# Bias stage by distance: one window per distance, read backwards and forwards, stored as shifted runs and loaded with a skewed stride

## The chip, the cores and the metric

The kernel runs on one core of one Trainium2 chip. The metric is the device time of the whole kernel in microseconds, the median of its runs; lower is better. Engines are named PE (TensorE), PEld (its weight loads), DVE (VectorE), ACT (ScalarE), POOL (GpSimd) and SP (SyncE, which here only issues DMAs).

## The reference

Three stages follow each other: attention with a learned relative bias, a mixture of eight experts, and a last network of three first layers and a maximum. Only the first one's bias is touched by the change:

```python
scores = (q @ k.T) / sqrt(64)                     # 4 batches, 8 heads, 576 x 576
rel = pos[:, None] - pos[None, :]
psi_rel = log1p(abs(rel))                         # depends on |i - j| alone
psi_i = log1p(maximum(pos[:, None], 1))           # depends on the row i alone
x = (psi_rel / psi_i)[..., None]
bias = maximum(x @ w1 + b1, 0) @ w2               # 1 -> 32 hidden -> 8 heads
scores = scores + bias.transpose(2, 0, 1)         # then softmax, @ v
```

So `bias[i, h, j]` is, for a row i, a function of the distance |i - j|. The bias is the same for all four batches.

## The kernel before

**The bias stage** (`bias_stage`, L60 to L176) makes the table `bias_table[i, h, j]` of 576 x 8 x 576 floats in DRAM before the attention begins. It has 36 steps of 16 rows. The 128 partitions hold 4 rows x 32 hidden units, and a step has 4 such groups of rows, called q here. For each group one instruction computes the hidden layer over all 576 columns j (a "window"): its input is a slice of a table of log-distances, `both`, that slides with the row (L94 to L96). The tables come in by one DMA (L99), 1148 + 144 columns wide.

- DVE makes three of the four windows (`tensor_scalar`, multiply and maximum, L124), ACT the fourth (`activation` with Relu, L140). The DVE form leaves out the first layer's bias; what is missing is a constant, `base`, that is added when the sums are copied out.
- PE multiplies each window by a block-diagonal `w2` (128 x 32), two halves of 288 columns, each group into its own 32 partitions of PSUM: 8 matmuls a step (L171). The profile counts two records for each, so 16. Three sets of banks take turns.
- ACT copies the sums of a step to `staged` (L147), 128 partitions (16 rows x 8 heads) x 576, and SP stores them (L105). `hid` and `staged` have three buffers each: DVE and ACT wait on `summed` before they write a buffer of `hid`, PE on `evacuated` before it writes a bank, ACT on `stored` before it writes a buffer of `staged`.

**What else is issued between the steps.** SP loads identity, keys and queries of the first unit ahead of step 0, those of the second unit behind step 4 (eight DMAs, L344 and L345), the values behind steps 20 and 22 (L379, L381), and the bias tiles of head 0 behind steps 9, 17, 25, 33 and 35: for each it first waits until the stores of the rows have landed (L481), then issues two loads (L452, L453, or L456 for the last). PE turns keys and queries behind step `TURN_AT` = 8, the remainder behind `TURN_LAST_AT` = 16; ACT copies them behind steps `NEAR_AT` = (10, 11) (L874, L876); DVE makes their remainders behind steps `REST_AT` = (13, 14) (L754, L755) and the last rows behind `LAST_AT` = 19 (L763, L765). Behind step 33 PE issues the first scores of the attention; behind step 35 DVE adds the first bias (L744). All of these orders are written out by hand, each engine in its own program order.

**The attention** (L676 on) then runs over 8 heads x 2 pairs of batches. For each tile of 128 rows PE makes scores (L592), DVE adds the bias and takes the maximum (L744), ACT the exponential (L854), PE turns the probabilities (L632) and multiplies by the values (L617). The bias tiles of the next head are loaded by SP as soon as DVE is done with the tile of this one (L461). The experts follow at about 360 us of the span.

The lines that matter most:

```python
last = nc.vector.tensor_scalar(hid[:, s % RING, q, :], window(u), scale[:, u:u + 1], nb1[:], ALU.mult, ALU.max)
...
sp.wait_ge(evacuated, s + 1)
sp.dma_start(rows_per_step[s], staged[:, s % RING, :]).then_inc(stored[s % RING], 16)
...
for a in range(2):
    for q in range(G):
        last = nc.tensor.matmul(banks(s)[q * HIDDEN:(q + 1) * HIDDEN, a, 0:HALF], w2bd[:],
                                hid[:, s % RING, q, a * HALF:(a + 1) * HALF], start=True, stop=True)
```

Of the kernel before, what the change touches and what calls it, by code (L numbers as in the profile page):

```python
# [56 lines left out]


def bias_stage(nc, sb, sem, w1, b1, w2, bias_dram, stored, space, banks, first_bank):
# [3 lines left out]
    G, ROWS, STEPS, RING = BIAS_G, BIAS_ROWS, BIAS_STEPS, BIAS_RING  # L63
    WIN = 2 * SEQ - 1 - (G - 1)
    DVE_Q = G - 1

    pos = np.arange(2 * SEQ - 1) - (SEQ - 1)
    log_dist = np.log1p(np.abs(pos).astype(np.float32)).astype(np.float32)
    windows = np.stack([log_dist[G - 1 - g:G - 1 - g + WIN] for g in range(G)])
# [4 lines left out]
    tables = np.repeat(np.concatenate([windows, per_row], axis=1), HIDDEN, axis=0)  # L74
# [3 lines left out]
    win, rows = both[:, 0:WIN], both[:, WIN:]  # L78
# [3 lines left out]
    base, unused = sb("base", [P, 1]), sb("unused", [P, 1])  # L82
    hid = nc.alloc_sbuf_tensor_at("hid", [P, RING, G, SEQ], F32, offset=space)
    staged = nc.alloc_sbuf_tensor_at("staged", [P, RING, SEQ], F32, offset=space + 4 * RING * G * SEQ)
# [6 lines left out]
    rows_per_step = bias_dram.rearrange("(s r) h j -> s (r h) j", r=ROWS)  # L91
    LOADS = 16 * (3 + G)

    def window(u):  # L94
        at = SEQ - G - G * u
        return win[:, at:at + SEQ]  # L96

    def sync(sp, after_step):
        sp.dma_start(both[:], tables_dram).then_inc(loaded, 16)  # L99
        for dst, src in ((w1c, w1), (b1c, b1.rearrange("(a k) -> a k", a=1))):  # L100
            sp.dma_start(dst[:], src.rearrange("a k -> k a").unsqueeze(0).broadcast_to([G, HIDDEN, 1])).then_inc(loaded, 16)
        after_step(sp, -1)
        for s in range(STEPS):
            sp.wait_ge(evacuated, s + 1)
            sp.dma_start(rows_per_step[s], staged[:, s % RING, :]).then_inc(stored[s % RING], 16)  # L105
            after_step(sp, s)

    def vector(dve, after_step):
        nc.vector.memset(w2bd[:], 0.0).then_inc(zeroed, 1)
        nc.vector.memset(base[:], 0.0).then_inc(base_zeroed, 1)  # L110
        dve.wait_ge(loaded, LOADS)
        nc.vector.tensor_scalar(nb1[:], b1c[:], -1.0, None, ALU.mult).then_inc(scales_done, 1)
        nc.vector.tensor_scalar(scale[:], rows, w1c[:], None, ALU.mult).then_inc(scales_done, 1)

        dve.wait_ge(const_mm, 1)
        dve.wait_ge(base_zeroed, 2)
        nc.vector.tensor_copy(base[0:DVE_Q * HIDDEN, :], first_bank[0:DVE_Q * HIDDEN, 0:1]).then_inc(base_done, 1)
        dve.wait_ge(scales_done, 2)
        for s in range(STEPS):
            if s >= RING:  # L120
                dve.wait_ge(summed, s - RING + 1)
            for q in range(DVE_Q):
                u = s * G + q
                last = nc.vector.tensor_scalar(hid[:, s % RING, q, :], window(u), scale[:, u:u + 1], nb1[:], ALU.mult, ALU.max)  # L124
            last.then_inc(hid_dve, 1)
            after_step(dve, s)

    def scalar(act, after_step):
        act.wait_ge(zeroed, 1)
        for g in range(G):  # L130
            act.dma_start(w2bd[g * HIDDEN:(g + 1) * HIDDEN, g * HEADS:(g + 1) * HEADS], w2).then_inc(loaded, 16)
        act.wait_ge(base_zeroed, 1)
        nc.scalar.activation(unused[:], base[:], ACT.Relu).then_inc(base_zeroed, 1)

        def hidden(s):
            if s >= RING:
                act.wait_ge(summed, s - RING + 1)
            for q in range(DVE_Q, G):
                u = s * G + q
                last = nc.scalar.activation(hid[:, s % RING, q, :], window(u), ACT.Relu, bias=b1c[:], scale=scale[:, u:u + 1])  # L140
            last.then_inc(hid_act, 1)
# [12 lines left out]
        for s in range(STEPS):  # L154
            if s + RING - 1 < STEPS:
                hidden(s + RING - 1)
            evacuate(s)
            after_step(act, s)

    def tensor(pe, before_step, after_step):  # L160
        pe.wait_ge(loaded, LOADS)
        for q in range(DVE_Q):
            last = nc.tensor.matmul(first_bank[q * HIDDEN:(q + 1) * HIDDEN, 0:1], w2bd[:], b1c[:], start=True, stop=True)
        last.then_inc(const_mm, 1)
        for s in range(STEPS):
            pe.wait_ge(hid_dve, s + 1)
            pe.wait_ge(hid_act, s + 1)
# [11 lines left out]
def stored_by(r, steps):  # L179

    return (steps - r + BIAS_RING - 1) // BIAS_RING


def build_attention(nc, q, k, v, w1, b1, w2, bias_dram, identity_dram, routing, x_dram, x_stored, x_tok, x_tok_at, stage, early_weights, near_done, w2_done, first_weights, stage_in):
# [9 lines left out]
    with ExitStack() as ctx:  # L194
# [239 lines left out]
        def sum_banks(s):  # L434
# [6 lines left out]
        bias_stored = sems("bias_stored", BIAS_RING)  # L441
        bias_sync, bias_vector, bias_scalar, bias_tensor, bias_sems = bias_stage(
            nc, sb, sem, w1, b1, w2, bias_dram, bias_stored, x_tok_at, sum_banks, t_ps[:, 1, :])
# [4 lines left out]
        def _(sp):  # L448
            def bias_tile(it, t):
                src = bias_dram[:, bass.ds(it, 1), :].rearrange("i a j -> i (a j)")  # L450
                if t < FULL:
                    sp.dma_start(bias[:, t, REM:], src[t * P:(t + 1) * P]).then_inc(bias_in[t], 16)  # L452
                    sp.dma_start(bias[:, t, 0:REM], src[t * P:(t + 1) * P, FULL * P:SEQ]).then_inc(bias_in[t], 16)  # L453
                else:
                    for half in range(2):
                        sp.dma_start(bias[half * REM:(half + 1) * REM, t, REM:], src[t * P:SEQ]).then_inc(bias_in[t], 16)  # L456
# [9 lines left out]
            def after_step(sp, s):  # L466
# [11 lines left out]
                if steps > 0 and steps % (P // BIAS_ROWS) == 0 or s == BIAS_STEPS - 1:  # L478
                    steps = SEQ // BIAS_ROWS if s == BIAS_STEPS - 1 else steps
                    for r in range(BIAS_RING):  # L480
# [1482 lines left out]
def build_program(nc, a):  # L1963
# [3 lines left out]
    bias_dram = nc.dram_tensor("bias_table", [SEQ, HEADS, SEQ], F32).ap()  # L1967
    x_tok_at = (nc.sbuf_base + 31) // 32 * 32
    with ExitStack() as ctx:
# [31 lines left out]
        build_attention(nc, a['q'], a['k'], a['v'], a['w1'], a['b1'], a['w2'], bias_dram, ident_dram, inputs,  # L2001
# [27 lines left out]
```

## Time and profile before

| | us |
|---|---|
| median of 3 runs | 1022.56 (1021.21 to 1023.55) |
| the profiled execution | 1028.92 |
| its span | 1027.1 |
| bias stage in it: first window to first bias addition | 6.60 to 64.17 |
| attention behind it, to the first matmul of the chain's end (L1496, which turns the attention's result) | to 359.8 |

The profiled execution took 6.4 us more than the median; 1.8 us of its time lie outside its span. Times inside the span are counted from its start. Busy times are of that one execution. A row of a view by lines reads: line, engine, operation, tile written <- tiles read, shape, number of instructions | busy time in us, mean ns of one | idle time of the engine just before them, and what ended it. The duration of one instruction overlaps the next one's by some 80 ns on DVE and more on ACT, so the pace is read from a run's total divided by its count.

### The profile page before, as it was taken

The numbers are of one execution on the slowest core, as the hardware profiler recorded it, in microseconds if no ns is written. First come the engines' busy times: TensorE is split into PE (matmuls) and PEld (weight loads), VectorE is DVE, ScalarE is ACT, GpSimd is POOL, SyncE is SP. The second block draws the span as 40 slices with busy tenths as digits, with TensorE's granted clock in tenths as the row PEclk, the third lists the DMA queues.
The fourth block names the chain that finished last, engine by engine and source line by source line (L and its number), as shares of the span: only waits on it lengthen the run. The fifth ranks groups of instructions, "written<-read, shape, count | busy, mean of one in ns | idle before, by whom it ended". The sixth has DMA issues, their size and how long they took to land.

```text
span 1027.1 us, 18990 instructions
## 1 busy us (share of the span) xinstructions
PE 962.7 (94%) x6432; PEld 791.8 (77%) x6432; DVE 532.9 (52%) x1066; ACT 391.0 (38%) x811; POOL 286.0 (28%) x310
## 2 busy tenths in 40 slices
PE   5789999999999874999999999999999999999998
PEld 2247676766767563888888888888999999999997
DVE  7987666676666457544444457444443333333331
ACT  6987777777777470341100034034311111101000
POOL 5204411001010036784300068178631111110100
PEclk9999999999999976899999999999999999999999
DMA  6665554445443166674300046146311010100001
GB/s 182 230 199 151 138 123 103 115 105 122 107 95 98 48 217 211 209 211 139 103 31 22 21 136 211 64 144 184 124 52 42 21 41 21 42 21 11 21 11 31
DMA packets 125751, 106.75 MB, mean 104 GB/s; under 512 B 88073, under 2 KB 91305, under 8 KB 125689
## 3 DMA queue, kind: packets, MB, share of 16 engines
q1 hardware_dynamic: 86408, 56.26, 19.2%
q10 hardware_dynamic: 33824, 34.03, 11.6%
q0 software_dynamic: 5456, 15.60, 4.7%
q8 instruction: 44, 0.72, 0.3%
q14 instruction: 19, 0.15, 0.0%
HBM read 79.24 MB, written 26.61 MB: 103 GB/s over the span
## 4 chain that ended last, share of the span: by engine, by line
PE 59%; POOL 2%; DVE 2%; issue 1%; ACT 0%; ACTq 0%
PE moe_banks L1638 22%; PE moe_banks L1559 13%; PE moe_banks L1593 12%; PE moe_banks L1655 7%; PE moe_banks L1577 2%; POOL slots L1327 2%; PE moe_banks L1496 1%; PE moe_banks L1544 1%; PE moe_banks L1621 1%; PE moe_banks L1505 0%; DVE slots L1802 0%; POOL x_tok L1365 0%; DVE in_lane L1740 0%; ACT x_tok L1457 0%; ACT slots L1435 0%
## 5 line engine op out<-in xcount | busy, mean ns | idle before, releaser
L1638 PE MATMUL moe_banks<-yT,slots 128*128 128x384 f32 x1080 | 193.2, 334 | 0.0
L1638 PEld LDWEIGHTS moe_banks<-yT,slots 128*128 128x128 f32 x1080 | 187.9, 188 | 0.6
L1327 POOL TENSOR_TENSOR slots<-x_tok,slots 128x512 fp32r<-128x512 f32 (+1 forms) x116 | 140.8, 1250 | 155.5 <-ACT slots L1435 155.3
L1435 ACT CAST slots<-x_tok 128x512 fp32r<-128x512 f32 (+1 forms) x116 | 67.9, 602 | 263.5 <-PE moe_banks L1559 128.0
L1559 PE MATMUL moe_banks<-slots,xT 128*128 x600 | 146.9, 401 | 1.2 <-DVE xT L1777 0.6
L1593 PE MATMUL moe_banks<-slots,hT 128*128 x600 | 140.3, 389 | 0.8 <-POOL slots L1327 0.8
L744 DVE CUSTOM_DVE_ANT_0 probs<-s_ps,bias 128x576 f32<-128x576 f32 x144 | 103.7, 753 | 65.5 <-PE s_ps L592 46.7
L1559 PEld LDWEIGHTS moe_banks<-slots,xT 128*128 128x128 f32 x600 | 113.4, 193 | 25.4 <-issue 1.8
L1593 PEld LDWEIGHTS moe_banks<-slots,hT 128*128 128x128 f32 x600 | 112.6, 188 | 24.4 <-issue 1.1
L854 ACT ACTIVATE probs<-probs,negmax 128x576 f32<-128x576 f32 x144 | 110.6, 770 | 14.7 <-DVE negmax L744 14.2
L1893 DVE TENSOR_TENSOR best<-best,moe_banks 128x384 f32<-128x384 f32 x36 | 19.9, 554 | 131.5 <-PE moe_banks L1638 127.2
L862 ACT COPY pT<-t_ps 128x512 f32<-128x512 f32 x112 | 65.0, 582 | 59.1 <-PE t_ps L632 59.0
L632 PE MATMUL t_ps<-ident,probs 128*128 128x128 f32 x576 | 80.0, 279 | 4.8 <-ACT probs L854 1.8
L525 POOL TENSOR_TENSOR kT<-last_T,one 128x128 fp32r<-128x128 f32 x32 | 14.9, 466 | 227.0 <-DVE last_T L765 227.0
L1655 PE MATMUL moe_banks<-wo,u 128*128 128x512 f32 x324 | 76.5, 393 | 0.0
L632 PEld LDWEIGHTS t_ps<-ident,probs 128*128 128x128 f32 x576 | 62.4, 140 | 17.3 <-issue 9.8
L1465 ACT COPY best<-moe_banks 128x384 f32<-128x384 f32 x33 | 15.9, 481 | 152.4 <-PE moe_banks L1638 152.4
L592 PE MATMUL s_ps<-kT,qT 64*128 64x288 f32 x768 | 67.8, 308 | 6.1 <-DVE negmax L744 6.1
L617 PE MATMUL ro_ps<-pT,v_raw 128*64 128x288 f32 x512 | 72.5, 415 | 0.7 <-ACT out_T L881 0.5
L592 PEld LDWEIGHTS s_ps<-kT,qT 64*128 64x128 f32 x768 | 53.1, 184 | 22.0 <-issue 16.3
L1373 POOL DMA_INDIRECT out<-o,out_row_of x15 | 14.7, 983 | 198.1 <-ACT o L1472 198.1
L1655 PEld LDWEIGHTS moe_banks<-wo,u 128*128 128x128 f32 x324 | 60.1, 188 | 12.2
(206 smaller groups left out, 1197.4 us busy)
## 6 DMA issues: line engine op xcount, KB each, us to landing
x_tok<-in_moe_w ACTq DMA_DIRECT2D x96, 256.0 KB
bias_table<-staged SPq DMA_DIRECT2D x36, 288.0 KB, 2.4
bias<-bias_table SPq DMA_DIRECT2D x32, 288.0 KB, 2.7
result_rows<-y SPq DMA_DIRECT2D x25, 256.0 KB, 2.0
x_tok<-in_moe_w ACTq DMA_DIRECT2D x24, 192.0 KB
k_raw<-in_k SPq DMA_DIRECT2D x32, 128.0 KB, 2.4
q_raw<-in_q SPq DMA_DIRECT2D x32, 128.0 KB, 2.5
v_raw<-in_v SPq DMA_DIRECT2D x32, 128.0 KB, 2.3
```

Of the source, the lines that this page charges most:

```text
L592: last = nc.tensor.matmul(s_ps[:, slot, half, 0:HALF], qT[u][a][lanes, s * P:(s + 1) * P], keys[c][lanes, at:at + HALF], start=(n == 0), s ...
L617: last = nc.tensor.matmul(o_ps[b * DH:(b + 1) * DH, 0:HALF], v_raw[u][:, b, jb, :], moving, start=(jb == 0), stop=(jb == FULL))
L632: last = nc.tensor.transpose(t_ps[:, bank, jb * P:(jb + 1) * P], probs[:, slot, at:at + P], ident[:])
L744: nc.vector.tensor_tensor_reduce(probs[:, step, b * SEQ:(b + 1) * SEQ].rearrange("p (a j) -> p a j", a=2), s_ps[:, slot, :, 0:HALF], bias[ ...
L854: nc.scalar.activation(row, row, ACT.Exp, bias=negmax[:, 2 * step + b:2 * step + b + 1], scale=-1.0, accum_out=sums[:, u, tile:tile + 1]). ...
L862: nc.scalar.copy(*turned_probs(u, s, b, bank)).then_inc(emptied[bank], 1)
L1327: nc.gpsimd.tensor_tensor(rest, raw(n, rows), near.bitcast(F32), ALU.subtract).then_inc(part_done(e, part)[0], 1)
L1435: nc.scalar.copy(near, raw(n, rows)).then_inc(near_done, 1)
L1559: return nc.tensor.matmul(h_ps[:, side, :], xT[t % 2][:, a, d * P:(d + 1) * P], weights(parity, b, d * FF + side * BANK), start=first, sto ...
L1593: last = nc.tensor.matmul(y_ps, hT[:, a, f * P:(f + 1) * P], weights(parity, b, 2 * PER_W + f * MODEL), start=(f == 0 and n == 0), stop=(f ...
L1638: last = nc.tensor.matmul(u_ps[m], final_weight(far, slots, m, d, a, f), yT[:, c, d, :], start=(d == 0 and k == 0), stop=(d == KD - 1 and ...
L1655: last = nc.tensor.matmul(o_ps[j], u[:, c, f, j * P:(j + 1) * P], wo[:, a, f, :], start=(f == 0 and k == 0), stop=(f == KF2 - 1 and k == 2))
```

## The change

Each window now has only the distances that the step needs, 0 to n - 1 with n = max(16 s + 17, 576 - 16 s): 576 at step 0, 304 and 305 in the middle (steps 17 and 18), 577 at step 35. All windows start at the table's first column, which has shrunk to 577 + 144 columns. PE reads a window backwards from distance 16 s + 16 to 0 and then forwards, 592 columns in all for all 16 rows of a step, so each row's 576 values sit at an offset of 16 - r in the run. The fold cuts one of the two halves (now 296 columns) in two, so a step has 12 matmuls in place of 8. In steps 4, 13, 22 and 31 DVE makes all four windows and ACT none. `staged` has four buffers of 592 columns. The table in DRAM has a pitch of 768 floats for a row and head; the loads use a row stride of 8 x 768 - 1 floats, which takes out the shift of one column from row to row. The places of five hand-written items move.

```diff
-    WIN = 2 * SEQ - 1 - (G - 1)
-    DVE_Q = G - 1
+BIAS_STAGES = 4
+BIAS_RUN = BIAS_ROWS + SEQ
+WIDE = 768
+BIAS_PITCH = HEADS * WIDE - 1
...
-    both = sb("both", [P, WIN + SEQ // G])
+    both = sb("both", [P, DISTANCES + SEQ // G])
...
+    def distances(s):
+        return max(ROWS * s + ROWS + 1, SEQ - ROWS * s)
+    def dve_windows(s):
+        return G if s % 9 == 4 else G - 1
+    def pieces(s, a):
+        low, high, turn = a * RUN // 2, (a + 1) * RUN // 2, ROWS * s + ROWS
+        out = []
+        if low < turn:
+            last = min(high, turn)
+            out.append((0, last - low, slice(turn - low, turn - last, -1)))
+        if high > turn:
+            first = max(low, turn)
+            out.append((first - low, high - low, slice(first - turn, high - turn)))
+        return out
...
-            sp.dma_start(rows_per_step[s], staged[:, s % RING, :]).then_inc(stored[s % RING], 16)
+            sp.dma_start(bias_flat[at:at + P * WIDE].rearrange("(p w) -> p w", w=WIDE)[:, 0:RUN],
+                         staged[:, s % STAGES, :]).then_inc(stored[s % STAGES], 16)
...
-            for q in range(DVE_Q):
-                u = s * G + q
-                last = nc.vector.tensor_scalar(hid[:, s % RING, q, :], window(u), scale[:, u:u + 1], nb1[:], ALU.mult, ALU.max)
+            for q in range(dve_windows(s)):
+                u, n = s * G + q, distances(s)
+                last = nc.vector.tensor_scalar(hid[:, s % RING, q, 0:n], both[:, 0:n], scale[:, u:u + 1], nb1[:], ALU.mult, ALU.max)
...
         def hidden(s):
+            if dve_windows(s) == G:
+                return
...
-                last = nc.scalar.activation(hid[:, s % RING, q, :], window(u), ACT.Relu, bias=b1c[:], scale=scale[:, u:u + 1])
+            nc.scalar.activation(hid[:, s % RING, G - 1, 0:n], both[:, 0:n], ACT.Relu, bias=b1c[:],
+                                 scale=scale[:, u:u + 1]).then_inc(hid_act, 1)
...
-            if s >= RING:
-                act.wait_ge(stored[s % RING], 16 * (s // RING))
-            nc.scalar.activation(staged[:, s % RING, :].rearrange("p (a j) -> p a j", a=2), banks(s)[:, :, 0:HALF],
-                                 ACT.Identity, bias=base[:]).then_inc(evacuated, 1)
+            if s >= STAGES:
+                act.wait_ge(stored[s % STAGES], 16 * (s // STAGES))
+            column = int(dve_windows(s) == G)
+            nc.scalar.activation(staged[:, s % STAGES, :].rearrange("p (a j) -> p a j", a=2), banks(s)[:, :, 0:RUN // 2],
+                                 ACT.Identity, bias=base[:, column:column + 1]).then_inc(evacuated, 1)
...
             for a in range(2):
-                for q in range(G):
-                    last = nc.tensor.matmul(banks(s)[q * HIDDEN:(q + 1) * HIDDEN, a, 0:HALF], w2bd[:],
-                                            hid[:, s % RING, q, a * HALF:(a + 1) * HALF], start=True, stop=True)
+                for first, end, run in pieces(s, a):
+                    for q in range(G):
+                        last = nc.tensor.matmul(banks(s)[q * HIDDEN:(q + 1) * HIDDEN, a, first:end], w2bd[:],
+                                                hid[:, s % RING, q, run], start=True, stop=True)
...
-        TURN_AT, NEAR_AT, REST_AT, TURN_LAST_AT, LAST_AT = 8, (10, 11), (13, 14), 16, 19
+        TURN_AT, NEAR_AT, REST_AT, TURN_LAST_AT, LAST_AT = 8, (9, 10), (15, 16), 18, 22
...
-                src = bias_dram[:, bass.ds(it, 1), :].rearrange("i a j -> i (a j)")
+                rows = bias_flat[BIAS_ROWS:BIAS_ROWS + SEQ * BIAS_PITCH].rearrange("(i x) -> i x", x=BIAS_PITCH)
                 if t < FULL:
-                    sp.dma_start(bias[:, t, REM:], src[t * P:(t + 1) * P]).then_inc(bias_in[t], 16)
+                    sp.dma_start(bias[:, t, REM:], rows[t * P:(t + 1) * P, bass.ds(it * WIDE, SEQ)]).then_inc(bias_in[t], 16)
```

## Rows read from the trace of the kernel before

**Rows 1.** The profile page: the engines' busy time.
```profile
PE 962.7 (94%) x6432; PEld 791.8 (77%) x6432; DVE 532.9 (52%) x1066; ACT 391.0 (38%) x811; POOL 286.0 (28%) x310
```

**Rows 2.** Stretches: us, length, busy of PE, PEld, DVE, ACT, POOL, clock, DMA share.
```profile
7.00:20.00 13.00, 9.69 (x124) 3.71 (x128) 13.00 (x25) 10.68 (x15) 13.00 (x25) 1.00 0.55 171
20.00:40.00 20.00, 15.60 (x213) 6.49 (x205) 19.53 (x41) 18.09 (x27) 1.10 (x3) 1.00 0.66 222
...
46.50:64.20 17.70, 14.61 (x200) 5.83 (x204) 17.70 (x38) 16.16 (x24) 0.00 (x0) 1.00 0.70 231
64.20:359.80 295.60, 278.92 (x2387) 202.45 (x2380) 190.69 (x525) 210.78 (x513) 45.80 (x76) 1.00 0.46 112
```

**Rows 3.** Groups by line in the first 165 us, the bias stage's and the bias addition.
```profile
L124 DVE TENSOR_SCALAR hid<-both,scale,nb 128x576 f32<-128x576 f32 x108 | 55.6, 591 | 0.2 <-DVE last_T L765 0.2
...
L744 DVE CUSTOM_DVE_ANT_0 probs<-s_ps,bias 128x576 f32<-128x576 f32 x52 | 37.4, 752 | 20.8 <-PE s_ps L592 15.7 <-PE s_ps L582 4.8 <-issue 0.2
```

**Rows 4.** DVE's timeline in a quiet stretch: start, length, instruction and count.
```profile
31.49 7.42 DVE L124 TENSOR_SCALAR hid<-both,scale,nb 128x576 f32<-128x576 f32 x15
```

**Rows 5.** GB/s moved in the first 7 us, 40 equal slices of 0.175 us.
```profile
GB/s 1 0 0 0 0 0 0 0 0 148 207 266 148 295 325 413 354 413 354 384 327 189 106 72 70 133 156 150 94 86 82 116 167 236 202 161 122 82 177 250
```

**Rows 6.** DVE by shape, whole span.
```profile
L1788 DVE CAST hT<-moe_banks 128x1024 fp32r<-128x1024 f32 x24 | 29.4, 1225 | 7.3 <-PE moe_banks L1577 6.4 <-issue 0.2
...
L1775 DVE CAST xT<-moe_banks 128x512 fp32r<-128x512 f32 x25 | 16.9, 677 | 0.0
L1900 DVE CAST u<-best 128x384 fp32r<-128x384 f32 x36 | 16.8, 465 | 1.2
...
L113 DVE TENSOR_SCALAR scale<-both,w1c 128x144 f32<-128x144 f32 x1 | 0.3, 284 | 0.0
```

**Rows 7.** L124 from 49 to 57 us: duration min/median/max in ns, first and last start.
```profile
L124 DVE TENSOR_SCALAR hid<-both,scale,nb x18: 566/568/570, 48.5 to 56.8; 128x576 f32<-128x576 f32 x18
```

**Rows 8.** ACT's timeline in a stretch where ACT sets its own pace.
```profile
33.30 0.89 ACT L140 ACTIVATE hid<-both,b1c,scale 128x576 f32<-128x576 f32 x1
34.05 0.77 ACT L147 ACTIVATE staged<-ro_ps,base 128x576 f32<-128x576 f32 x1
34.68 0.90 ACT L140 ACTIVATE hid<-both,b1c,scale 128x576 f32<-128x576 f32 x1
```

**Rows 9.** ACT by shape, whole span.
```profile
L1435 ACT CAST slots<-x_tok 128x512 fp32r<-128x512 f32 x96 | 58.5, 621 | 251.2 <-PE moe_banks L1559 128.0 <-POOL slots L1327 67.1 <-PE moe_banks L1593 27.7
...
L1435 ACT CAST slots<-x_tok 128x384 fp32r<-128x384 f32 x20 | 9.5, 511 | 12.3 <-POOL slots L1327 11.1 <-POOL far_weights L1327 1.2
```

**Rows 10.** PE's timeline: two steps back to back, a late step, the small matmuls.
```profile
23.36 2.15 PE L171 MATMUL s_ps<-hid,w2bd 128*32 128x288 f32 x32
...
58.42 1.18 PE L171 MATMUL s_ps<-hid,w2bd 128*32 128x288 f32 x16 [0.29 <-DVE hid L124]
...
6.19 0.28 PE L163 MATMUL t_ps<-b1c,w2bd 128*32 128x1 f32 x6 [6.19 <-DMA w2bd<-in_w]
```

**Rows 11.** Waits in the first 165 us: waiter <- awaited, total, times, longest.
```profile
ACT staged L147 <- DMA bias_table<-staged: 5.0, 4, 1.9
```

**Rows 12.** SP's timeline: the second unit's loads (first and last of eight), last bias tile.
```profile
17.13 0.43 SPq L344 DMA_DIRECT2D k_raw<-in_k  x1
...
21.78 0.52 SPq L345 DMA_DIRECT2D rem_raw<-in_q  x1
...
71.41 1.13 SPq L456 DMA_DIRECT2D bias<-bias_table  x2
```

**Rows 13.** DMA issues in the first 165 us: KB each, median us to landing.
```profile
bias<-bias_table SPq DMA_DIRECT2D x15, 288.0 KB, 2.8
```

**Rows 14.** DVE's timeline: bias addition of head 0's fifth tile.
```profile
77.45 0.76 DVE L744 CUSTOM_DVE_ANT_0 probs<-s_ps,bias 128x576 f32<-128x576 f32 x1
```

**Rows 15.** The stretch, as in rows 2, with PE's lowest clock (the 0.67).
```profile
390.00:410.00 20.00, 10.03 (x32) 7.36 (x32) 12.98 (x26) 0.00 (x0) 15.43 (x16) 0.67 0.81 253
```

**Rows 16.** The chain that ended last, its first large piece: start, length, what.
```profile
359.80 6.64 PE moe_banks L1496 x32
```

More of the change, by code:

```diff
@@ L56, with bias_stage @@
 BIAS_RING = 3
-def bias_stage(nc, sb, sem, w1, b1, w2, bias_dram, stored, space, banks, first_bank):
-    G, ROWS, STEPS, RING = BIAS_G, BIAS_ROWS, BIAS_STEPS, BIAS_RING
-    WIN = 2 * SEQ - 1 - (G - 1)
-    DVE_Q = G - 1
-    pos = np.arange(2 * SEQ - 1) - (SEQ - 1)
-    log_dist = np.log1p(np.abs(pos).astype(np.float32)).astype(np.float32)
-    windows = np.stack([log_dist[G - 1 - g:G - 1 - g + WIN] for g in range(G)])
+BIAS_STAGES = 4
+BIAS_RUN = BIAS_ROWS + SEQ
+WIDE = 768
+BIAS_PITCH = HEADS * WIDE - 1
+assert BIAS_ROWS + BIAS_RUN < WIDE
+def bias_stage(nc, sb, sem, w1, b1, w2, bias_flat, stored, space, banks, first_bank):
+    G, ROWS, STEPS, RING, STAGES = BIAS_G, BIAS_ROWS, BIAS_STEPS, BIAS_RING, BIAS_STAGES
+    RUN, DISTANCES = BIAS_RUN, SEQ + 1
+    log_dist = np.log1p(np.arange(DISTANCES).astype(np.float32)).astype(np.float32)
     row = np.arange(SEQ)
@@ L72, in bias_stage @@
     per_row = np.ascontiguousarray(per_row.reshape(SEQ // G, G).T)
-    tables = np.repeat(np.concatenate([windows, per_row], axis=1), HIDDEN, axis=0)
+    tables = np.repeat(np.concatenate([np.broadcast_to(log_dist, (G, DISTANCES)), per_row], axis=1), HIDDEN, axis=0)
     tables_dram = nc.inline_tensor(np.ascontiguousarray(tables), name="bias_tables").ap()
-    both = sb("both", [P, WIN + SEQ // G])
-    win, rows = both[:, 0:WIN], both[:, WIN:]
+    both = sb("both", [P, DISTANCES + SEQ // G])
+    rows = both[:, DISTANCES:]
     scale = sb("scale", [P, SEQ // G])
@@ L90, in bias_stage, with acted @@
     summed, evacuated = sem("bias_summed"), sem("bias_evacuated")
-    rows_per_step = bias_dram.rearrange("(s r) h j -> s (r h) j", r=ROWS)
     LOADS = 16 * (3 + G)
-    def window(u):
-        at = SEQ - G - G * u
-        return win[:, at:at + SEQ]
+    def distances(s):
+        return max(ROWS * s + ROWS + 1, SEQ - ROWS * s)
+    def dve_windows(s):
+        return G if s % 9 == 4 else G - 1
+    def acted(s):
+        return sum(dve_windows(n) < G for n in range(s + 1))
+    def pieces(s, a):
[8 more added lines that the diff above has]
+        return out
     def sync(sp, after_step):
@@ L179, in stored_by, with build_attention @@
 def stored_by(r, steps):
-    return (steps - r + BIAS_RING - 1) // BIAS_RING
-def build_attention(nc, q, k, v, w1, b1, w2, bias_dram, identity_dram, routing, x_dram, x_stored, x_tok, x_tok_at, stage, early_weights, near_done, w2_done, first_weights, stage_in):
+    return (steps - r + BIAS_STAGES - 1) // BIAS_STAGES
+def build_attention(nc, q, k, v, w1, b1, w2, bias_flat, identity_dram, routing, x_dram, x_stored, x_tok, x_tok_at, stage, early_weights, near_done, w2_done, first_weights, stage_in):
     GROUPS = 2
@@ L449, in bias_tile @@
             def bias_tile(it, t):
-                src = bias_dram[:, bass.ds(it, 1), :].rearrange("i a j -> i (a j)")
+                rows = bias_flat[BIAS_ROWS:BIAS_ROWS + SEQ * BIAS_PITCH].rearrange("(i x) -> i x", x=BIAS_PITCH)
                 if t < FULL:
-                    sp.dma_start(bias[:, t, REM:], src[t * P:(t + 1) * P]).then_inc(bias_in[t], 16)
-                    sp.dma_start(bias[:, t, 0:REM], src[t * P:(t + 1) * P, FULL * P:SEQ]).then_inc(bias_in[t], 16)
+                    sp.dma_start(bias[:, t, REM:], rows[t * P:(t + 1) * P, bass.ds(it * WIDE, SEQ)]).then_inc(bias_in[t], 16)
+                    sp.dma_start(bias[:, t, 0:REM],
+                                 rows[t * P:(t + 1) * P, bass.ds(it * WIDE + FULL * P, REM)]).then_inc(bias_in[t], 16)
                 else:
                     for half in range(2):
-                        sp.dma_start(bias[half * REM:(half + 1) * REM, t, REM:], src[t * P:SEQ]).then_inc(bias_in[t], 16)
+                        sp.dma_start(bias[half * REM:(half + 1) * REM, t, REM:],
+                                     rows[t * P:SEQ, bass.ds(it * WIDE, SEQ)]).then_inc(bias_in[t], 16)
             def bias_rows(it):
@@ L479, in after_step @@
                     steps = SEQ // BIAS_ROWS if s == BIAS_STEPS - 1 else steps
-                    for r in range(BIAS_RING):
+                    for r in range(BIAS_STAGES):
                         sp.wait_ge(bias_stored[r], 16 * stored_by(r, steps))
@@ L1966, in build_program @@
     result_dram = nc.dram_tensor("result_rows", [SLOTS, MODEL], F32).ap()
-    bias_dram = nc.dram_tensor("bias_table", [SEQ, HEADS, SEQ], F32).ap()
+    bias_flat = nc.dram_tensor("bias_table", [SEQ * HEADS * WIDE], F32).ap()
     x_tok_at = (nc.sbuf_base + 31) // 32 * 32
```

26 lines of the change are left out of this document (14 added, 12 removed).

## The prediction

> **What bounds the kernel now.** I read the page first: PE is busy 94% of the span, DVE 52%, and the chain that ended last runs mostly over PE [rows 1]. That average hides the stage of the change. In the stretches up to 64.2 us DVE is busy 13.00 of 13, 19.53 of 20 and 17.70 of 17.7 us, ACT 82% to 91%, PE 75% to 83%; from 64.2 to 359.8 us it is PE, with 278.92 of 295.60 [rows 2]. The groups by line say the same: DVE's 108 windows take 55.6 us and wait 0.2 us in all [rows 3]. So DVE sets the length of the bias stage, from 6.60 us on, and PE that of the attention. The bias additions wait for PE's scores and for no bias tile [rows 3]. The chain's first large piece, at 359.80, is PE's [rows 16]; what ends the attention earlier starts the experts earlier, and no load at a fixed time lies between. A microsecond off DVE's program in the stage should therefore be a microsecond off the kernel, until ACT, PE or the stores become the slower ones.
>
> **DVE's windows, the main term.** Before: 108 windows, 55.6 us, 0.515 us each [rows 3]. In a quiet stretch 15 take 7.42 us, 0.495 each [rows 4]; the mean is higher where POOL is busy too [rows 2]. The change makes it 112 windows: four more at 0.515 are +2.1 us. The columns saved, 576 - n, summed over the 36 steps are 4,878; three windows a step make 14,634, and the fourth window of steps 4, 13, 22 and 31 (64, 208, 207, 63) brings 15,176. What a column costs no row of L124 shows, since all have one width. Two rows bound it: from a 384-wide copy (465 ns) to the 576-wide window (568 ns in a quiet stretch) it is 0.54 ns a column; from the 144-wide instruction L113 (284 ns) it is 0.66 [rows 6, 7]. That is 8.2 or 10.0 us. I take 0.54, since 384 to 576 is nearest to where the change moves (304 to 577). Sum: 2.1 - 8.2 = -6.1 us; bounds -5.8 and -7.9.
>
> L124's 568 ns less 576 x 0.54 leaves 257 ns that a shorter window does not lose; at 304 columns, 53% of the work, the pace falls only to 0.35 from 0.495, 70%. A rule that speaks against the change says this: the Trainium skill, VectorE: DVE Perf Modes, section on the TRN2 errata, holds that instructions reading SBUF pay a fixed extra each, so that tiles should have 512 elements or more. By its slope of one column per 1.92 GHz cycle (0.52 ns) the saving would be 7.9 us in place of 8.2, an estimate from that page.
>
> **The start.** PE, and with it DVE and ACT, waits until 6.19 us for the small loads [rows 10], which lie behind the table's load of 128 x 1292 x 4 bytes = 661 KB. The table becomes 128 x 721 x 4 = 369 KB. At some 350 GB/s, the rate of the middle of these 7 us [rows 5], the missing 292 KB are worth up to 0.8 us, or nothing if the small loads' own latency decides. I take -0.4, the middle.
>
> **ACT.** Where it sets its own pace a step takes 34.68 - 33.30 = 1.38 us, of which 0.75 behind the hidden window and 0.63 behind the copy out [rows 8]. A column from SBUF costs (621 - 511)/128 = 0.86 ns [rows 9]. Before: 36 x 1.38 = 49.7 us, with the copies of keys and queries (two at 0.6) 50.9. After: four windows less (-3.0), 4,336 columns less (-3.7), copies 16 wider (+0.5): 44.7 us. DVE's is 112 windows at 49.5 us and the other 2.0 us that it does in the stage (L754, L755, L763, L765): 51.5. In the middle it is closer. For steps 5 to 29 a full step is 1.16 us on ACT at n = 304, 1.39 - 272 x 0.00086, and three windows on DVE are 3 x (0.495 - 0.147) = 1.04. Over steps 5 to 30 I sum 34.4 us for DVE with its other work and 32.3 for ACT, to which 1 to 3.5 us of waiting for stores come. So ACT costs 0 to 1.5 us there.
>
> **PE.** Two steps back to back took 2.15 us, a single one 1.18 with its tail, so some 1.0 us a step in a row [rows 10]. 592 in place of 576 columns are +0.03. The third piece is two more groups of records (each matmul is two). Six records of one column took 0.28 us, three of them 0.19, so a small group costs up to 0.09 [rows 10]. A step is then 1.03 to 1.21 us, below DVE at both ends of the stage (three windows at 576: 1.5), and about ACT's 1.16 in the middle. Reading backwards I price as forwards; no row shows it (below). Together ACT and PE: bounds 0 and +2.5 us, taken +1.0, since the buffers of `hid` let DVE run up to three steps ahead.
>
> **Stores, SP and the moved items.** A store is 128 rows of 2,368 in place of 2,304 bytes, +3% on 36 x 288 KB. The DMA share in the stage is 0.55 to 0.70 [rows 2]; the same work in 9% less time is 0.6 to 0.77. Behind step 4 SP is taken for 5.2 us by eight loads, 17.13 to 22.30, and the stores queue behind them; ACT waits four times, 5.0 us, for stores [rows 11, 12]. Before, DVE covered that. The fourth buffer adds one step of about 1.4 us to the cover, so I leave this inside the +1.0. The moved items issue what they did, nothing more: ACT's copies one step sooner, DVE's remainders two later, so that ACT's copy is always done (saves at most the 0.3 us that DVE lost at L754). SP's queue is not reordered. The five bias tiles of head 0 keep their places: the last is issued at 71.41 to 72.54, lands some 2.8 us later and is first used at 77.45 [rows 12 to 14]; 2 us of cover move along with the stage, and if it were gone the loss would be what exceeds them. The later loads have a whole head's time.
>
> Loads now start at any multiple of 4 bytes. Rows: a tile lands 2.8 us after its issue, and no bias addition waits for one [rows 3, 13], so a slower load stays free up to that cover.
>
> **Sum.** -0.4 (start) - 6.1 (windows) + 1.0 (ACT, PE, stores) = -5.5 us. DVE's first bias addition moves from 64.17 to about 58.7. The profiled execution's 1028.92 would become 1023.4; the median shown, 1022.56, is 6.4 lower than that execution, and I apply the same difference to it: 1017.1. This case alone runs from -0.8 - 7.9 = -8.7 to -5.8 + 2.5 = -3.3, that is 1013.9 to 1019.3.
>
> **Rivals.**
> - *The stores bound.* With DVE and ACT nearly even, the 5.0 us that ACT waits [rows 11] come onto the path, and denser stores make them longer. For: shares of 0.70 already, and SP's 5.2 us. Against: the fourth buffer, and DVE never waited. The gain falls by 2.5 to 4.5 us: 1019.5 to 1021.6, middle 1020.5.
> - *Odd widths lose DVE's pace (slower).* From step 18 on n is odd. Copies out of PSUM cost (1225 - 677)/512 = 1.07 ns a column [rows 6], the windows 0.54: they run at double rate. If that needs an even width, 18 steps x 3 + 2 windows of 24,696 columns in all cost 0.53 ns more each: +13.1 us, net +7.6: 1030.2. It decides once more than 10,400 of those columns run at the slow rate. No row has an odd width. The Trainium skill, VectorE: DVE Perf Modes, section on what auto-detection checks, asks for even outermost sizes or equal ones in source and destination; here they are equal, so by that page it does not happen.
> - *Backward reading is slow on PE (slower too).* The backward columns are 16 s + 16, 10,656 in all. At half rate each adds 1.0/576 us, 1.7 ns, so that step 35 takes 1.0 + 1.0 us against 1.5 on DVE. From step 12 on it is 24 x 1.1 + 9,408 x 0.0017 = 42.4 us for PE, against DVE's 29.4 for three windows a step and 2.8 for the extra windows and its other work: +10 less the 5.5, some 1027. No row for or against.
> - *The gain arrives but is given back.* The attention could wait for tile 4, or PE's clock, granted at 0.67 between 390 and 410 us [rows 15], could fall or rise at another place. A fifth more or less over the 10 us that PE is busy there is 2 us; inside the range.
> - *DVE's column costs more*, 0.66 ns or above, and nothing else binds: 1013.5.
>
> **How the numbers follow.** A measurement of this kernel can tell about 0.2%, 2 us, from no change. Forecast 0.62; stores bound 0.18; larger gain 0.07; odd widths 0.06; backward reading 0.07. Faster by over 2 us (below 1020.5): 0.62 + 0.07 + half of the stores' case = 0.78. Within 2 us: the other half, 0.09. Slower: the two slow cases, 0.13. The range 1013.2 to 1021.8 holds the forecast, the larger gain and nearly all of the stores' case, 0.85 in sum, and leaves out the slow ones.
>
> **What would show it.** Right: L124 in many widths, 112 windows of about 49.5 us, the 304-wide some 0.14 us shorter; the first bias addition near 58.7; the first matmul of the next part 5 to 6 us before 359.80; L171 with 24 records a step at about 1.1 us. Stores bound: ACT's waits for `bias_table` above 5 us and DVE idle before L124 by microseconds. Odd widths: windows of step 18 nearly 0.2 us longer than those of step 17. Backward: late steps on PE near 2 us with DVE waiting for `summed`. The prediction is wrong if the stage ends after 61 us, or if it ends early and the kernel does not.

## The result, and the profile after

The changed kernel takes 1020.12 us (median of 16 runs, 1017.04 to 1022.5), the kernel before, run beside it, 1023.48 (16 runs, 1020.97 to 1025.49). The ratio is 0.9966, 95% interval 0.9956 to 0.9977: faster by 0.34%, 3.4 us. The profiled execution took 1019.65 us, its span is 1017.9.

First the stretches, in the columns of [rows 2] (us, length, busy time of PE, PEld, DVE, ACT, POOL, clock, DMA share, GB/s). They are not cut at the same times, but they show the same picture with one difference: DVE is no longer busy all the time.

```profile
7.00:20.00 13.00, 10.47 (x190) 5.13 (x192) 13.00 (x26) 10.42 (x16) 12.94 (x25) 1.00 0.58 174
20.00:40.00 20.00, 17.93 (x357) 9.87 (x353) 18.90 (x49) 17.05 (x29) 0.35 (x1) 1.00 0.71 241
...
46.50:60.00 13.50, 10.51 (x208) 6.99 (x212) 12.72 (x28) 10.17 (x16) 0.00 (x0) 1.00 0.82 285
```

Between 20 and 40 us DVE is busy for 18.90 us, where before it was 19.53; the DMA share between 46.5 and 60 us is 0.82, where it had been 0.70. DVE's timeline through the stage (start, length, instruction and count, idle time ahead of it and what ended it; a row takes the shape of its first instruction):

```profile
6.34 21.81 DVE L154 TENSOR_SCALAR hid<-both,scale,nb 128x576 f32<-128x576 f32 x47
29.05 1.18 DVE L154 TENSOR_SCALAR hid<-both,scale,nb 128x336 f32<-128x336 f32 x3 [0.90 <-PE s_ps L204]
...
30.88 1.15 DVE L154 TENSOR_SCALAR hid<-both,scale,nb 128x320 f32<-128x320 f32 x3
...
32.54 5.47 DVE L154 TENSOR_SCALAR hid<-both,scale,nb 128x304 f32<-128x304 f32 x15
38.16 1.62 DVE L154 TENSOR_SCALAR hid<-both,scale,nb 128x369 f32<-128x369 f32 x4 [0.15 <-PE s_ps L204]
...
40.46 18.76 DVE L154 TENSOR_SCALAR hid<-both,scale,nb 128x385 f32<-128x385 f32 x40 [0.15 <-DVE last_T L800]
60.27 0.76 DVE L779 CUSTOM_DVE_ANT_0 probs<-s_ps,bias 128x576 f32<-128x576 f32 x1 [1.05 <-PE s_ps L627]
```

The lengths of the windows add up to 50.0 us for 112, against 55.6 for 108 [rows 3]. The first bias addition comes at 60.27 us in place of 64.17: 3.9 us. DVE now waits where it had not, above all 0.90 us near 28 us and 1.05 us at the very end. The waits and the groups by shape say why and how (waiter <- awaited, total, times, longest; then instructions as in [rows 6]):

```profile
ACT staged L179 <- DMA bias_table<-staged: 6.9, 6, 2.5
...
DVE hid L154 <- PE s_ps L204: 1.1, 2, 0.9
```

```profile
L154 DVE TENSOR_SCALAR hid<-both,scale,nb 128x512 f32<-128x512 f32 x4 | 2.2, 604 | 0.0
L154 DVE TENSOR_SCALAR hid<-both,scale,nb 128x513 f32<-128x513 f32 x4 | 1.9, 532 | 0.0
...
L154 DVE TENSOR_SCALAR hid<-both,scale,nb 128x577 f32<-128x577 f32 x3 | 1.5, 562 | 0.0
...
L154 DVE TENSOR_SCALAR hid<-both,scale,nb 128x305 f32<-128x305 f32 x3 | 1.1, 431 | 0.0
L154 DVE TENSOR_SCALAR hid<-both,scale,nb 128x304 f32<-128x304 f32 x3 | 1.1, 430 | 0.0
```

Odd and even widths cost the same (305 and 304 columns: 431 and 430 ns). But 512 columns, in the first 13 us, take 604 ns, and 513, late in the stage, 532: POOL is busy in the first 13 us (12.94 us between 7 and 20) and idle late in the stage.

How the end of the stage is lost can be read in ACT's and PE's timelines:

```profile
56.17 0.75 ACT L179 ACTIVATE staged<-s_ps,base 128x592 f32<-128x592 f32 x1 [1.50 <-DMA bias_table<-staged]
56.82 0.83 ACT L171 ACTIVATE hid<-both,b1c,scale 128x545 f32<-128x545 f32 x1
```

```profile
57.76 1.22 PE L204 MATMUL t_ps<-hid,w2bd 128*32 128x296 f32 x24 [1.59 <-DVE hid L154]
58.90 1.06 PE L627 MATMUL s_ps<-kT,qT 64*128 64x288 f32 x12
```

ACT waits 1.50 us for an earlier store to land before it may overwrite a staging buffer. Only then does it make its window of step 33, until 57.65, and PE starts step 33 at 57.76 and the scores behind it at 58.90. The profile names DVE's windows as what PE waited for; those of step 33 had ended 1.4 us before, so it was ACT's. DVE is through with its program 1.05 us before the scores are there.

### The profile page after: what moved, and what is told of

The parts are those of the page before. It is cut to its first block, busy times and chain, and to the rows that moved or that the text cites. A ratio compares the mean times of both kernels' runs of the same rounds, so it can differ in the third digit from the quotient of the medians.

```text
span 1017.9 us, 19575 instructions
## 1 busy us (share of the span) xinstructions
PE 960.7 (94%) x6722; PEld 796.5 (78%) x6722; DVE 526.8 (52%) x1071; ACT 385.4 (38%) x807; POOL 285.5 (28%) x310
## 4 chain that ended last, share of the span: by engine, by line
PE 58%; POOL 5%; issue 1%; DVE 1%; ACT 0%; ACTq 0%; POOLq 0%
PE moe_banks L1673 22%; PE moe_banks L1628 12%; PE moe_banks L1594 12%; PE moe_banks L1690 7%; POOL slots L1362 3%; PE moe_banks L1612 2%; PE moe_banks L1531 1%; POOL x_behind L1372 1%; PE moe_banks L1579 1%; POOL x_tok L1372 1%; PE moe_banks L1656 1%; PE moe_banks L1540 0%; POOL x_tok L1400 0%; DVE in_lane L1775 0%; ACT slots L1470 0%
```

## The experiments

Each ran beside the kernel before on the same chip; ratios are to that, and "first addition" is the start of the first bias addition, 64.17 in the profile of before. Single profiles of one kernel differ: the changed kernel showed 60.27 and 60.64. "Next part" is the start of PE's first 32 transposes behind the attention, 359.80 before, 356.39 and 356.87 changed.

**The changed kernel again.** No edit; the yardstick.

> The changed kernel unaltered, as the yardstick for the runs beside it. Expected: 3.4 us (0.34%) faster than the kernel before, first bias addition at 60.3 us of the span where before had 64.2.

Measured: 1018.38 us, ratio 0.9948 (0.9932 to 0.9964). This is a little better than the 0.9966 of the first comparison, and the intervals overlap; differences between experiments below 0.2% are therefore read in the profiles, not in the times.

**Full windows.**

```diff
     def distances(s):
-        return max(ROWS * s + ROWS + 1, SEQ - ROWS * s)
+        return DISTANCES
```

> The changed kernel with every window at its full 577 columns on DVE and ACT (fold, stores, loads and 112 windows as changed). Theory 1, the shorter windows are the whole gain: DVE's windows take 7.9 us more (15,200 columns at 0.52 ns), the first bias addition comes at about 66.5 to 68 and the kernel is 3 to 4.5 us slower than before. Rival, the smaller table, the fourth stage buffer and the rest of the rearrangement carry part of the gain: about as fast as before or faster, first bias addition at 64 or earlier.

Measured: 1024.48 us, ratio 1.0008 (0.9995 to 1.0021), first addition 65.58, next part 361.33. That is 6.1 us slower than the changed kernel (1018.38), which ran on the same chip. DVE's timeline:

```profile
6.23 25.91 DVE L154 TENSOR_SCALAR hid<-both,scale,nb 128x577 f32<-128x577 f32 x50
32.78 1.55 DVE L154 TENSOR_SCALAR hid<-both,scale,nb 128x577 f32<-128x577 f32 x3
...
34.85 9.39 DVE L154 TENSOR_SCALAR hid<-both,scale,nb 128x577 f32<-128x577 f32 x19
...
44.91 20.74 DVE L154 TENSOR_SCALAR hid<-both,scale,nb 128x577 f32<-128x577 f32 x40
```

The windows take 57.6 us, 7.6 more than in the changed kernel for 15,288 columns more in its windows: 0.50 ns a column. The shorter windows are worth 7.6 us of DVE's program, and without them the change has no gain. The time lost is less than theory 1 said (0.9 in place of 3 to 4.5 us against before), since the waits go at the same time: ACT waits 2.0 us for stores, DVE never for `summed`. So the saved columns are worth 5.3 us of the stage (65.58 less 60.27); nearly all of the rest is turned into waits.

**Seven staging buffers.**

```diff
-BIAS_STAGES = 4
+BIAS_STAGES = 7
```

> The changed kernel with seven staging buffers in place of four. Theory 1, ACT's waits for stores (6.9 us) are what keeps 2 us of the gain back: ACT's waits for bias_table fall under 1 us, DVE's idle time inside the stage (0.9 us near 29 us) and the last wait for the scores (1.05 us) go, first bias addition at 58.3 to 58.8, 1.5 to 2 us faster than the changed kernel. Rival 1, those waits are covered by DVE: same time as the changed kernel within 0.5 us. Rival 2, DMA is simply full: ACT waits no more but PE, and SP's last bias tiles come later, less than 0.7 us won.

Measured: 1017.61 us, ratio 0.9935 (0.9919 to 0.9951), first addition 58.08, next part 355.20. The waits of its first 75 us:

```profile
ACT staged L179 <- DMA bias_table<-staged: 1.7, 2, 1.3
DVE probs L779 <- DMA bias<-bias_table: 1.5, 1, 1.5
```

ACT's waits fell from 6.8 to 1.7 us (under 1 was expected), DVE waits neither for `summed` nor for the first scores, and the stage ends 2.2 to 2.6 us earlier: the waits for stores are what held the gain of the stage back. Of this 1.2 to 1.7 us reach the next part. The whole kernel is 0.8 us faster than the changed one on the same chip, where 1.5 to 2 were expected; the intervals overlap, so the times alone don't show it. What is late next is the fifth bias tile of head 0, the fourth rival's mechanism: 1.5 us of waiting at the fifth addition.

**Fourth tile behind the last store**, on top of seven buffers.

```diff
+                if s == BIAS_STEPS - 1:
+                    for r in range(BIAS_STAGES):
+                        sp.wait_ge(bias_stored[r], 16 * stored_by(r, 32))
+                    bias_tile(0, 3)
-                if steps > 0 and steps % (P // BIAS_ROWS) == 0 or s == BIAS_STEPS - 1:
+                if steps in (8, 16, 24) or s == BIAS_STEPS - 1:
```

> Seven staging buffers, and head 0's fourth bias tile loaded behind the last store in place of ahead of the last two. Theory: with seven buffers the stage ended at 58.1 us but 1.5 us came back as a wait of the bias addition for the fifth tile, since SP stood at the fourth tile's wait with the last two stores behind it. With the order turned the fifth tile lands 2 to 3 us earlier, that wait goes, first matmul of the next part 1 to 1.5 us earlier than with seven buffers alone (355.2), kernel 2.5 to 3 us faster than the changed one. Rival, the fourth tile now comes late in its place: a wait of the same size at the fourth bias addition.

Measured: 1016.36 us, ratio 0.9931 (0.9917 to 0.9945), first addition 57.82, next part 353.45, no wait for a tile or a store. The next part comes 1.75 us earlier than with seven buffers alone, a little more than the 1 to 1.5 expected; the ratios (0.9931 and 0.9935) are too close to tell. SP had stood at a wait for the older stores with the two last stores queued behind it: with seven buffers alone it issued nothing from 59.9 to 63.06 us, then the fourth tile, and the last two stores from 63.92 on.

**Spread loads**, with four buffers.

```diff
-                if s == 4:
-                    keys_queries(sp, 0, 1)
+                if 4 <= s < 12:
+                    unit_load(sp, s - 4)
```

> The changed kernel (four staging buffers) with the second unit's eight loads issued one behind each of the steps 4 to 11 in place of all behind step 4. Theory 1, SP's 5 us block ahead of the stores is what makes ACT wait 2.5 us near 25 us and DVE 0.9 us near 28 us: both go, first bias addition near 59.6, 0.5 to 1 us faster than the changed kernel; the end of the stage (ACT waiting 1.5 us for a store near 56 us) stays. Rival, the DMA engines are full there whatever the order: the same waits at another step, same time.

Measured: 1020.33 us, ratio 0.9964 (0.9948 to 0.998), first addition 60.16, next part 357.13: no gain, as the rival said. ACT still waits 6.4 us in six places, the longest now 1.8, and DVE's wait of 0.9 us is gone, but 0.66 us came back a few steps later and 1.24 us at the end. The block of SP made one of the waits, not their sum. What sets the sum is how long a store takes to land against the ring of four. The profile pages give this time, as in [rows 13]; here are the kernel before, the changed one, full windows, and the kernel before with seven buffers (below):

```profile
bias_table<-staged SPq DMA_DIRECT2D x36, 288.0 KB, 2.4
bias_table<-staged SPq DMA_DIRECT2D x36, 296.0 KB, 3.3
bias_table<-staged SPq DMA_DIRECT2D x36, 296.0 KB, 3.0
bias_table<-staged SPq DMA_DIRECT2D x36, 288.0 KB, 2.7
```

A store that is 3% larger lands 0.9 us later. Full windows have the new stores in a stage that is no faster than before, and they still take 3.0 us, so the quicker succession is not the whole reason. Each figure is of one profile, and no run separates the longer rows from their pitch of 768 floats.

**POOL's loads out of the stage**, in two places. In the first, they leave `first_split` for the gap behind the first head's places:

```diff
-            pool.wait_ge(*bias_sems["loaded"])
-            routing["load"](pool)
...
             place_last(0, 0)
-            token_bias(pool)
             place_last(0, 1)
+            pool.wait_ge(*bias_sems["loaded"])
+            routing["load"](pool)
+            token_bias(pool)
```

> The changed kernel with POOL's routing loads (24 DMA issues, 7 to 20 us) and its token bias moved behind the second place_last, out of the bias stage. Theory 1, POOL's activity lengthens DVE's windows by some 0.06 us each while it lasts (3.0 us over the stage): the windows of 448 to 576 columns go from about 0.60 us to the 0.50 to 0.57 of the late ones, DVE's stage shortens by 2 to 2.5 us, the kernel by 1 to 2.5 us (less if ACT and the stores take over as the bound). Rival, the early windows are long for another reason (the loads of inputs, ACT or PE reading the same memory): widths in the first 13 us keep their durations and the time is the changed kernel's within 0.5 us.

Measured: ratio 0.9976 (0.9965 to 0.9988), 1020.71 us; first addition 59.32, next part 358.67. DVE's first 47 windows took 20.36 us in place of 21.81, and the stage is 1 us shorter where 2 to 2.5 were expected. The kernel, expected to be 1 to 2.5 us faster, is 2.3 us slower than the changed one on the same chip. POOL was then busy with loads from 67 to 81 us and made the splits of the early weights only after 88, and the places of the next head, which PE's scores need, until 94.7:

```profile
94.87 1.06 PE L627 MATMUL s_ps<-kT,qT 64*128 64x288 f32 x12 [2.46 <-DVE kT L789]
```

PE waits 2.46 us there (the profile names DVE; POOL's `place_last` ended just before). Second place, in a gap behind head 2, `routing["load"]` ahead of `place_last(3, 0)` and `token_bias` behind it:

> The changed kernel (four staging buffers) with POOL's routing loads and token bias moved to a gap of POOL's in the attention, behind the places of head 2. Moved right behind the bias stage they took 21 us of POOL ahead of the places and splits that the attention's next head waits for, and the kernel lost 2 us there. Theory 1: here the gain of the bias stage stays: first bias addition near 59.3 and next part's first matmul near 355.6, 1 to 1.5 us faster than the changed kernel. Rival, POOL's moved work delays the places of head 3 as well: same time or slower than the changed kernel.

Measured: 1018.58 us, ratio 0.9955 (0.9941 to 0.9969), first addition 60.24, next part 356.56: the time of the changed kernel. The windows are quicker, as the groups by shape and the timeline show:

```profile
L154 DVE TENSOR_SCALAR hid<-both,scale,nb 128x512 f32<-128x512 f32 x4 | 1.9, 541 | 0.1
...
L154 DVE TENSOR_SCALAR hid<-both,scale,nb 128x528 f32<-128x528 f32 x3 | 1.5, 552 | 0.0
```

```profile
6.42 20.66 DVE L154 TENSOR_SCALAR hid<-both,scale,nb 128x576 f32<-128x576 f32 x47
30.62 0.82 DVE L154 TENSOR_SCALAR hid<-both,scale,nb 128x336 f32<-128x336 f32 x2 [3.54 <-PE s_ps L204]
```

512 columns in 541 ns in place of 604. But the 1.2 us that DVE won by 27 us it then waited, with more: 3.54 us, behind a 3.01 us wait of ACT for a store. The quicker windows are there and the gain of 1 to 1.5 us is not; with four buffers the stores are the bound at that point, whoever arrives earlier.

**All four together** (seven buffers, spread loads, fourth tile last, POOL's loads behind head 2).

> Seven staging buffers, spread loads, fourth tile behind the last store and POOL's loads in the attention, together. If the effects add: first bias addition near 56.8 to 57.3, no wait for stores or tiles, 4 to 5 us faster than the changed kernel, about 1015. Rival, ACT or PE becomes the bound once DVE's windows are quick and nothing waits for stores: first bias addition at 57.8 or later and 2.5 to 3 us faster.

Measured: 1015.3 us, ratio 0.9916 (0.9902 to 0.993), first addition 56.56, next part 352.37. No wait for a store or a tile; DVE waits 0.2 us in the stage. Against seven buffers with the fourth tile last, the first addition comes 1.26 us earlier and the next part 1.08 us, though spread loads and POOL's move had each moved the first addition by 0.1 us or less with four buffers. DVE's windows take 48.3 us in place of 49.85 there, so it is POOL's move that pays here.

**Three windows on DVE in every step**, first on the changed kernel, then on the combination.

```diff
     def dve_windows(s):
-        return G if s % 9 == 4 else G - 1
+        return G - 1
```

> The changed kernel with four staging buffers and POOL's loads in place, but three windows on DVE and one on ACT in every step. With stores and POOL out of the way this division was worth 1.9 us of the stage. Theory 1, here ACT stands on the path at its waits for stores, so that four more windows on ACT take back most of what DVE saves: first bias addition at 59.8 to 60.8, same time as the changed kernel within 0.1%. Rival, the division alone is worth its 1.6 us here too: first bias addition at 58.5 to 59.2 and 1 us or more faster than the changed kernel.

Measured: 1019.53 us, ratio 0.9963 (0.9949 to 0.9976), first addition 60.68, next part 357.07: nothing, as theory 1 said. DVE's wait for the scores at the end is 1.79 us in place of 1.05.

> The combination of seven buffers, spread loads, fourth tile last and POOL's loads in the attention, with three windows on DVE and one on ACT in every step (108 and 36). With stores and POOL out of the way DVE waits 0.2 us and ACT has slack. Theory 1, DVE is the only bound then: four windows less, 1.6 us off its program, first bias addition near 55.0 to 55.5 and about 1 to 1.5 us faster than the combination. Rival, ACT becomes the bound where n is small (1.16 us a step against DVE's 1.05): first bias addition at 56.0 or later, no gain or a loss.

Measured: 1013.72 us, ratio 0.9908 (0.9889 to 0.9927), first addition 54.68, next part 350.48. This is the fastest version, some 9.5 us ahead of the kernel before. Its first addition and its next part come 1.9 us before those of the combination; the two ratios' intervals overlap. Its windows take 46.35 us (108), and the one listed wait inside the stage is 0.2 us:

```profile
6.55 20.60 DVE L154 TENSOR_SCALAR hid<-both,scale,nb 128x576 f32<-128x576 f32 x48
27.80 1.14 DVE L154 TENSOR_SCALAR hid<-both,scale,nb 128x320 f32<-128x320 f32 x3
...
29.46 6.71 DVE L154 TENSOR_SCALAR hid<-both,scale,nb 128x304 f32<-128x304 f32 x18
...
36.85 17.90 DVE L154 TENSOR_SCALAR hid<-both,scale,nb 128x385 f32<-128x385 f32 x39 [0.15 <-DVE last_T L814]
```

Even here DVE is the bound, and ACT and PE are not: the four windows that the change moves to DVE relieve ACT, which was late by its waits for stores and not by its work.

**Backward pieces read forwards.**

```diff
-            out.append((0, last - low, slice(turn - low, turn - last, -1)))
+            out.append((0, last - low, slice(0, last - low)))
```

> The changed kernel with the backward pieces read forwards (same lengths, pieces and count; the bias left of the diagonal is then another one). Theory 1, direction costs nothing: late steps on PE stay at 1.22 us, first bias addition at 60.3 to 60.6, same time as the changed kernel. Rival, backward reading costs PE something that the modelled matmul times hide: PE's late steps shorter and the stage 0.5 us or more shorter.

Measured: PE's steps late in the stage, where nearly all columns would be read backwards, take 1.21 us against 1.22 (and two in a row 2.55 against 2.56). The ends of matmuls are modelled in a profile, but the starts agree too: from the start of step 33 to that of the scores behind it PE takes 1.19 us forwards and 1.14 backwards, and from the start of step 35 1.16 both ways. So these rows show no cost of the direction on PE. The rival's other sign did come: first addition 58.81 and next part 355.77, 1.5 and 0.6 us earlier than in the changed kernel. In that profile ACT waits 0.75 and 0.44 us for stores near the end in place of 1.50, and DVE does not wait for the scores; PE's times do not explain that, and the cause stays open. The whole took 1044.5 us, ratio 1.0214, and cannot be compared: the other bias gives other tokens to the experts, and the time is lost behind 650 us, in the experts.

**The kernel before with seven staging buffers** (`staged`, `stored` and their waits with 7 in place of `RING`).

> The kernel before with seven staging buffers in place of three. Theory 1, DVE alone set its bias stage, so that ACT's 5.0 us of waiting for stores was covered: ACT's waits fall under 2 us, first bias addition stays at 64.0 to 64.3, same time within 0.1%. Rival, the waits cost something there too: first bias addition 0.5 us or more earlier.

Measured: 1022.2 us, ratio 0.9986 (0.9974 to 0.9998), first addition 63.72, next part 359.16. ACT waits for no store any more (5.0 us before) and only 0.45 us of it arrives in the stage, 0.28 of it the wait for ACT's copy of the keys. This lies between theory 1 and its rival: the first addition is earlier than the 64.0 expected, and the kernel is 0.14% faster where 0.1% was the limit. So before, nearly all of the waits were covered; after the change they are not. With seven buffers on both sides the change moves the first addition from 63.72 to 58.08, 5.6 us, about what its windows save (49.8 us in place of 55.5).

## Why the prediction was right, and where it was too large

The sign and the main mechanism were right: DVE's program sets the pace of the stage, and 3.4 of the 3.9 us by which the stage ends earlier reach the next part and the kernel's time. The size was not: 3.4 us in place of 5.5. The range held the result because it had room for the stores' rival; 1020.1 is above the 1013.9 to 1019.3 of the forecast's own case. The signs named ahead are divided as well. The windows shortened as forecast, but the first addition came at 60.27 and not near 58.7, the next part 3.4 us earlier and not 5 to 6, and ACT's waits for stores rose above 5 us, the rival's sign, with 2.1 us of waiting on DVE. So the rival given 0.18 happened in part. 0.9 of the 3.0 us between forecast and result is the reference: 16 runs of before have a median of 1023.48, the three shown then 1022.56. The rest is in the size of the terms:

- **The windows**, -6.1: measured -5.6 (50.0 for 55.6 us). The column costs 0.50 ns by full windows against short ones, not 0.54; the bound of 0.66 from L113 was wrong. The rule of the Trainium skill, VectorE: DVE Perf Modes, TRN2 errata, came closer: 0.52 ns and a fixed part for each instruction. The trace agrees: 577 columns take 562 ns and 305 still 431, that is 0.48 ns a column and some 285 ns that stay.
- **The start**, -0.4: the first window began at 6.34 and 6.63 us in the two profiles of the changed kernel, for 6.60. PE's first small matmuls come earlier (5.63 us for 6.19 in the first of them), but DVE now has a second copy of `base` (0.17 us) ahead of its first window.
- **ACT, PE and stores**, +1.0: this is the step that failed in size. The prediction said that the fourth buffer adds a step of cover, priced the new stores at 3% by their bytes, and left the waits inside +1.0. A store's median time to landing went from 2.4 to 3.3 us, 38% more. DVE's waits rose by 1.05 us inside the stage and by 1.05 at its end, against 0.28 saved at the keys, 1.8 in all, and behind the first addition another 0.5 us stays out: the last copy out ends 3.0 us behind the first addition (62.53 + 0.76) where it was 2.5. That is 2.3 us for the +1.0. With seven buffers 2.2 to 2.6 us of the stage come back, so it is shown that too few buffers cost them; why a store takes longer to land is not. ACT's own work was not it: in the combination it does the same windows, and with four more, and nothing waits.
- **PE**: 1.03 to 1.21 us a step; 1.1 in a row (two in 2.23), 1.22 for one with its tail. No bound anywhere. The 0.19 us that the forecast reads for three one-column records is what a single one takes, so its price of a small group had no row behind it.
- **The moved items** kept their cover, and **tile 4** did too, but it is the next to be late, as soon as the stage ends 2 us earlier.
- **Odd widths**: no cost (431 and 430 ns). The Trainium skill, VectorE: DVE Perf Modes, section on what auto-detection checks, lets equal odd sizes keep the double rate; the trace agrees. **Backward reading**: no cost on PE (1.22 and 1.21 us). **A column at 0.66 ns**: no.
- **Loads at any multiple of 4 bytes**: a tile of 288 KB lands 2.7 us after its issue in the attention, before and after, and no addition waits for one.

POOL's share was seen (0.515 against 0.495 us) but carried along as part of the mean. By the windows of the changed kernel with and without POOL's loads and token bias it is 1.7 us of the stage (49.99 and 48.3).

## What to carry to other kernels

When one engine covers the waits of the others, price those waits as if they were on the path before counting what that engine saves: here 1.8 of 5.6 us went into waits for a ring of staging buffers that had hardly mattered before, and three buffers more gave them back. An optimisation tried behind such a bound (POOL's loads, the division of windows) showed nothing here and was worth 1 to 2 us of the stage once the bound was gone, so a null result holds only for the bound under which it was measured. In a queue that both waits and issues, put the transfers that others wait for ahead of the waits.

## What the runs showed of the hardware that was not expected

DVE's windows are slowed by POOL's work. While POOL issues its loads (6 to 20 us), 512 columns take 604 ns, and 541 where the loads are moved away; the other widths from 448 to 576 lose 11 to 87 ns in the same stretch. Where POOL computes the token bias, 433 columns take 593 ns, and 493 where that is moved away (changed kernel, then POOL's work behind head 2):

```profile
L154 DVE TENSOR_SCALAR hid<-both,scale,nb 128x433 f32<-128x433 f32 x3 | 1.6, 593 | 0.0
```

```profile
L154 DVE TENSOR_SCALAR hid<-both,scale,nb 128x433 f32<-128x433 f32 x3 | 1.3, 493 | 0.0
```

In the first stretch no run separates POOL's issuing from the traffic of what it loads.

The same 32 transposes of the next part took 6.64, 5.35 or 3.69 us, by the chain and PE's timeline, in kernels that reach them at 359.80, 356.39 and 356.87 us, each behind the same 2.00 us gap of PE. The stretches around them (before, changed, changed again; the eighth field is the clock granted):

```profile
360.00:367.00 7.00, 7.00 (x56) 6.83 (x59) 2.59 (x4) 4.27 (x8) 3.82 (x3) 0.58 0.41 108
```

```profile
356.40:362.00 5.60, 5.60 (x44) 5.43 (x48) 2.35 (x5) 3.74 (x8) 2.89 (x3) 0.70 0.38 100
```

```profile
356.80:361.00 4.20, 4.13 (x52) 3.99 (x56) 2.54 (x5) 3.46 (x7) 2.28 (x2) 1.00 0.32 74
```

At 0.58 most of them ran at 1.2 GHz, at 1.00 all at 2.4. Over all 14 profiles these transposes took 3.68 or 3.69 us six times, 5.18 to 5.35 seven times and 6.64 once, whatever the edit. The two profiles of the changed kernel differ by 1.7 us at this place alone, half of what the change is worth, and the profile of before stands 3 us above the quickest. So a single profile's total says little about such a change; the starts of the next part, which lie ahead of this place, say more.
